# Unrolling TensorE's second step and reordering the first step of a local attention and MLP kernel

**Profile.** The page is one execution under the profiler, slowest core; times in us unless marked ns, Lnnn a source line. Parts: engine busy times, 40 slices in busy tenths (PEclk is TensorE's granted clock), DMA queues, the critical chain, the costliest instruction groups (busy, mean ns, idle before and its releaser), DMA issues.

```text
span 1165.9 us, 32356 instructions
## 1 busy us (share of the span) xinstructions
PE 1145.4 (98%) x13348; PEld 1133.2 (97%) x13348; DVE 902.6 (77%) x1165; ACT 768.9 (66%) x842; POOL 119.3 (10%) x74
## 2 busy tenths in 40 slices
PE   6899999999999999999999999999999999999998
PEld 5789999999999999999999999999999999999998
DVE  7877777987777977778877778877779777779744
ACT  5557666677666667666766666776666676667674
POOL 1001111011111011111011110011110111110111
PEclk9989999999999999999999999999999999999999
DMA  7001110111100111101111101111101111001000
GB/s 221 10 31 52 51 51 13 38 51 51 51 29 26 47 51 51 51 17 34 51 51 51 51 13 38 51 51 51 49 16 38 51 51 51 26 26 50 14 15 28
DMA packets 18508, 51.06 MB, mean 44 GB/s; under 512 B 2242, under 2 KB 9793, under 8 KB 18493
## 3 DMA queue, kind: packets, MB, share of 16 engines
q1 hardware_dynamic: 18373, 50.57, 12.9%
q10 hardware_dynamic: 120, 0.28, 0.1%
HBM read 38.25 MB, written 12.58 MB: 44 GB/s over the span
## 4 chain that ended last, share of the span: by engine, by line
PE 94%; DVE 1%; ACT 0%; issue 0%; DVEq 0%
PE hp L738 46%; PE op L760 44%; PE op L767 3%; PE hp L669 1%; DVE g_lo L569 0%; PE hp L675 0%; ACT r L360 0%; DVE g_hi L562 0%; DVE out_sb L585 0%; DVE out_sums L581 0%; ACT r L364 0%; DVE wo L533 0%; DVE xT L548 0%; DVE xT L538 0%; ACT xT L338 0%
## 5 line engine op out<-in xcount | busy, mean ns | idle before, releaser
L760 PE MATMUL op<-wo,g_hi 64*128 64x384 f32 x4096 | 618.1, 357 | 3.0 <-DVE g_lo L569 1.9
L767 PE MATMUL op<-wo,g_lo 64*128 64x192 f32 x4096 | 596.7, 247 | 0.0
L760 PEld LDWEIGHTS op<-wo,g_hi 64*128 64x128 f32 x4096 | 570.8, 184 | 5.0 <-DVE g_lo L569 2.3
L767 PEld LDWEIGHTS op<-wo,g_lo 64*128 64x128 f32 x4096 | 568.4, 188 | 0.2
L738 PE MATMUL hp<-xT,w_hi 64*128 64x512 f32 x3072 | 538.3, 392 | 5.7 <-DVE wo L533 5.2
L360 ACT ACTIVATE r<-hp 128x1024 f32<-128x1024 f32 x256 | 257.5, 1018 | 349.4 <-PE hp L738 342.8
L738 PEld LDWEIGHTS hp<-xT,w_hi 64*128 64x128 f32 x3072 | 395.9, 185 | 12.5 <-issue 5.5
L738 PE MATMUL hp<-xT,w_lo 64*128 64x512 f32 x1536 | 397.3, 392 | 0.0
L569 DVE TENSOR_TENSOR g_lo<-r,g_hi 128x1024 fp32r<-128x1024 f32 x256 | 313.3, 1224 | 41.6 <-ACT g_hi L371 34.7
L364 ACT ACTIVATE r<-r 128x1024 f32<-128x1024 f32 x256 | 271.0, 1059 | 6.1
L738 PEld LDWEIGHTS hp<-xT,w_lo 64*128 64x128 f32 x1536 | 237.8, 185 | 2.6
(11 more groups left out here) (49 smaller groups left out, 285.8 us busy)
## 6 DMA issues: line engine op xcount, KB each, us to landing
x_in<-in_x SPq DMA_DIRECT2D x30, 960.0 KB, 4.9
out<-out_sb SPq DMA_DIRECT2D x31, 384.0 KB, 2.3
w_in<-in_weight_gen SPq DMA_DIRECT2D x32, 112.0 KB, 2.0
wo_raw<-in_moe_w_out SPq DMA_DIRECT2D x4, 384.0 KB, 6.4
w_raw<-in_moe_w_in SPq DMA_DIRECT2D x4, 256.0 KB, 5.8
x_in<-in_x SPq DMA_DIRECT2D x1, 768.0 KB, 6.1
w_raw<-in_moe_w_in SPq DMA_DIRECT2D x8, 64.0 KB, 5.7
x_in<-in_x SPq DMA_DIRECT2D x1, 384.0 KB, 4.2
```

The lines of the kernel that those rows point to most:

```text
L760: nc.tensor.matmul(op[:, t, 0:2 * D], g_hi[rows[h], g % 2, j, t * P:(t + 1) * P], wo[rows[h], k, :, :].rearrange("p a d -> p (a d)"), star ...
L767: mm = nc.tensor.matmul(op[:, t, 0:D], g_lo[rows[h], g % 2, j, t * P:(t + 1) * P], wo[rows[h], k, 0, :], start=False, stop=(k == FT - 1 an ...
```

**Old kernel.**

| what | value |
|---|---|
| median of 3 runs | 1168.19 us (1167.51 to 1356.44) |
| profiled execution | 1167.85 us, span 1165.9 us |
| TensorE matmuls busy (PE) | 1145.4 us, 98% |
| TensorE weight loads busy (PEld) | 1133.2 us, 97% |
| VectorE busy (DVE) | 902.6 us, 77% |
| ScalarE busy (ACT) | 768.9 us, 66% |
| GpSimd busy (POOL) | 119.3 us, 10% |
| chain that ended last | PE 94%, DVE 1% |

**Reference program.**

```python
def attn(x, weight_gen):                 # x (4, 4096, 192), weight_gen (4, 4096, 8, 7)
    w = exp(weight_gen - max over the 7 taps)
    w = w / (sum(w) + 1e-9)
    x_pad = x with 6 zero rows before each sequence
    out[s, h, :] = sum over k of w[s, h, k] * x_pad[s + k, h, :]   # 8 heads of 24 columns
    return out

def moe(x, w_in, w_out, s, b):           # 16384 tokens, w_in 192x2048, w_out 2048x192
    r = maximum(x @ w_in, 0)
    g = s * (r * r) + b
    return g @ w_out
```

**Patch.** TensorE's second step (`step(1)`) is taken out of the loop, which now runs from 2, and is written out. The wait for all four groups of `wo_lo_ready`, which stood between the first step and the second, is gone; in the second step the wait for the last group stands ahead of the `second_product` that uses it. In the first step, the column sums of group 1 move among the transposes, those of group 2 stand after the first group's first product, and the wait for the bias stands inside the first `second_product`, ahead of its third and fourth tiles. VectorE rounds pair 0 itself, and ScalarE rounds pairs 3 and 5 (`hi_of_odd_g`), in the first step alone. VectorE's, ScalarE's and the loads' order changes accordingly.

```diff
@@ loads @@
             load_wo(0)
+            load_wo(1)
             sp.wait_ge(w_shifted, 1)
             load_w(1)
             load_w1(1)
-            load_wo(1)
+            load_wo(2)
             load_first_x(1)
             load_halo(sp, 1, ((1, 120), (121, 7)))
-            load_wo(2)
             load_wo(3)
@@ ScalarE @@
+            def hi_of_odd_g(q):
+
+                act.wait_ge(square_done, q + 1)
+                if q >= 4:
+                    act.wait_ge(g_used, q // 2 - 1)
+                nc.scalar.activation(g_hi[:, q // 2 % 2, PAIR:GROUP, :], r[:, 1, :].rearrange("p (f n) -> p f n", f=PAIR),
+                                     ACT.Copy).then_inc(g_hi_odd_ready, 1)
...
-                    if q % 2 == 0:
+                    if q % 2 == 0 and not (first and q == 0):
                         hi_of_g(i, q, first)
+                    if first and q in (3, 5):
+                        hi_of_odd_g(q)
                     if first and q == 1:
                         hi_of_w1(2)
-                    if first and q == 2:
                         hi_of_wo(2)
...
             hi_of_wo(0)
-            hi_of_w1(1)
+            hi_of_wo(1)
             hi_of_attn_a(0, first=True)
             first_hi_of_attn_b()
-            hi_of_wo(1)
+            hi_of_w1(1)
@@ VectorE @@
                 if q % 2:
-                    nc.vector.tensor_copy(g_hi[:, buf, tiles, :], pair).then_inc(g_hi_odd_ready, 1)
+                    if not rounded:
+                        nc.vector.tensor_copy(g_hi[:, buf, tiles, :], pair).then_inc(g_hi_odd_ready, 1)
                     dve.wait_ge(g_hi_odd_ready, i * NG + q // 2 + 1)
-                elif last_pair:
+                elif own_rounding:
...
-                split_g(0, 0, True)
+                split_g(0, 0, True, own_rounding=True)
+                taps(1, 1, range(1, 2), FETCH, halo=True)
                 split_g(0, 1, True)
                 bias_of_colsum()
+                lo_of_w1(2)
                 lo_of_wo(1)
-                lo_of_w1(2)
-                taps(1, 1, range(1, 5), FETCH, halo=True)
+                taps(1, 1, range(2, 5), FETCH, halo=True)
                 split_g(0, 2, True)
-                split_g(0, 3, True)
+                split_g(0, 3, True, rounded=True)
+                lo_of_w1(3)
                 lo_of_wo(2)
-                lo_of_w1(3)
                 taps(1, 1, range(5, K), FETCH, halo=True)
                 split_g(0, 4)
-                split_g(0, 5)
+                split_g(0, 5, rounded=True)
@@ TensorE @@
-                if first:
+                if first or split_now:
                     pe.wait_ge(wo_lo_ready, g + 1)
...
+                    if first and g == 0 and n == 1:
+                        pe.wait_ge(bias_ready, 1)
...
                     if first and g == 0:
-                        column_sums(1)
+                        column_sums(2)
                     if g > 0:
                         if first and g == 1:
-                            column_sums(2)
                             column_sums(3)
-                            pe.wait_ge(bias_ready, 1)
...
-                        second_product(i - 1, NG - 1)
+                        second_product(i - 1, NG - 1, split_now=second)
...
                 if k == 3:
                     column_sums(0)
+                if k == 2:
+                    column_sums(1)
             step(0, first=True)
-            pe.wait_ge(wo_lo_ready, NG)
-            with pe.Fori(1, STEPS - 1) as i:
+            step(1, second=True)
+            with pe.Fori(2, STEPS - 1) as i:
                 step(i)
```

More of the change, by code:

```diff
@@ L552, in lo_of_attn, with split_g @@
                 nc.vector.tensor_copy(xT2[D2:P, 1, :], xT2[0:D2, 1, :].bitcast(F32)).then_inc(t_lo_both_ready, 1)
-            def split_g(i, q, first=False, last_pair=False):
+            def split_g(i, q, first=False, own_rounding=False, rounded=False):
                 n = i * PAIRS + q
@@ L656, in _ @@
             step(STEPS - 1, 0, 0, last=True)
-            split_g(STEPS - 1, PAIRS - 2, last_pair=True)
+            split_g(STEPS - 1, PAIRS - 2, own_rounding=True)
             split_g(STEPS - 1, PAIRS - 1)
@@ L742, in first_product, with second_product @@
                         mm.then_inc(h_ready, 1)
-            def second_product(i, g, first=False, last=False, transposes_next=False):
+            def second_product(i, g, first=False, last=False, transposes_next=False, split_now=False):
                 n_before = i * NG + g
-                if first:
+                if first or split_now:
                     pe.wait_ge(wo_lo_ready, g + 1)
@@ L786, in column_sums, with step @@
                     mm.then_inc(colsum_ready, 1)
-            def step(i, first=False, last=False):
+            def step(i, first=False, second=False, last=False):
                 for g in range(NG):
```

**Forecast.** TensorE, busy 98% of the span, was taken as the bound; 7.4 us from the wait between the steps plus 1.0 us from the first step made 8.4 us: 1168.2 - 8.4 = 1159.8 us, range 1157 to 1165 us.

**Effect.** Faster: a run takes 0.73% less time than it did.

The changed kernel takes 1158.91 us (median of 4 runs, 1158.40 to 1159.53). The ratio to the kernel before is 0.9927, with a 95% interval of 0.9914 to 0.9940: it is faster by 0.73%, 8.5 us. The medians of this comparison, 1168.17 us for the kernel before, are 9.3 us apart. One of the four runs of the kernel before took 1356.44 us, and the ratio leaves it out. The profiled execution took 1159.53 us and has a span of 1157.6 us, 8.3 us less than before.

The account below looks back on a forecast made before the run.

Parts of the forecast that it names:

- the hole between the steps: Between TensorE's first and second steps: moving the wait behind the first product fills 5.24 us idle at full clock, saving 7.4 us.
- The short wait that is left: Ahead of the second step's second product: 1 us or so of idle time stays, and the clock isn't expected to fall.
- The other side of the forecast: First step, short wait and loop entry: starving, clock falls and 2 to 3 us of instruction loading eat the gain; 1169 us.
- The starving of TensorE in the first step: First step: rewritten loads and ScalarE's later rounding leave TensorE without work for some 3 us, and its clock falls.
- The first step: End of VectorE's first step, and with it the last remainder of w_out, comes 1 to 1.5 us earlier.
- 1.2 us of column sums moved ahead and saved behind: TensorE's first step: group 1's sums delay the first product by about 1.2 us but are missing behind it, so even.
- two casts less on VectorE: VectorE's first step: two casts of 0.69 us vanish in front of remainders for which TensorE waits.
- a wait for the bias gone: First step: the bias no longer holds the first tiles; no size of its own given.

**Why the prediction was right.**

**The main cause: the hole between the steps.** The forecast said that TensorE stands 5.24 us for a remainder which its next product doesn't use, then runs that product at half clock, and that putting the product into the hole saves 7.4 us. That held. The kernel before with only the wait moved took 1160.02 us against 1167.32 us, 7.3 us less (6.7 us by the ratio of 0.9943, 4.8 to 8.6 us by its interval), and the changed kernel with only the wait put back took 1165.21 us, so only 2.1 us of the gain were left. In the changed kernel's trace the second product behind the hole starts 67.03 - 59.01 = 8.0 us earlier, and the first step's earlier end gives only 0.65 us of that (its last remainder of w_out, and its last matmul as well, come 0.65 us earlier).

**The two parts of the hole.** Idle time went from 5.24 to 0.79 us, which is 4.4 us. The rest is the clock: the product in the hole took 7.08 us at a granted clock of 0.50 (1.2 GHz) for most of it, and its like takes 4.16 us at 1.00. That this is due to TensorE's standing still was shown by a run and not only read from the trace: with the wait kept, and filled by 46 matmuls whose result nobody reads, the clock stayed at 1.00, the product took 4.24 us, and the kernel took 1165.49 us against 1167.49 us, ratio 0.9981 [0.9972, 0.9991]. The price varies between traces: 7.08 us in the kernel before, 6.53 us with the wait put back, 6.26 us with the step written out alone, so 2.1 to 2.9 us. The Trainium skill, "TensorE: Matmul & The Clock Gate", in "What's actually happening", puts it so that "the default state is throttled, and activity releases the throttle"; by that rule, the trace agrees: 0.50 behind 5.24 us of idle time, 1.00 behind the same stretch filled.

**The short wait that is left doesn't cost the clock.** That was forecast without proof. The 0.79 us at 59 us left the granted clock at 1.00 in the changed kernel, and so did the 0.80 us in the trace of the kernel with the wait moved alone. It isn't a safe rule, though: in the changed kernel with the rounding of two pairs put back on VectorE, waits of 0.65 and 0.95 us in the first step, 1.8 us apart, were followed by a clock of 0.50 and a loss of 1.57 us. That kernel took 1162.35 to 1162.99 us in three runs and 1159.92 us, at a mean clock of 1.000, in a fourth. The same pair of waits with 0.65 and 0.23 us, in the changed kernel, was not followed by a fall.

**The unrolling costs nothing, and gives nothing, that can be measured.** The other side of the forecast had 2 to 3 us for instruction loading. The step written out alone, with the wait left in place, took 1166.64 us against 1167.32 us, ratio 0.9997 [0.9988, 1.0007], so a cost above 0.8 us is ruled out. The starving of TensorE in the first step that went with it, some 3 us, didn't come either: its waits in that step got shorter.

**The first step was mis-sized twice, in opposite directions.** The forecast said 1 to 1.5 us: 1.2 us of column sums moved ahead and saved behind, two casts less on VectorE, and a wait for the bias gone. Its sum then took 1.0 us of that.

- It is too small for what the order does. Compared like for like, with the first column sums taking 1.36 us in both, the changed order with the old wait has the last remainder of w_out at 57.38 us instead of 59.60, 2.2 us earlier, and the kernel takes 2.1 us less. On TensorE the waits for the bias and the remainders in the first step fell from 2.85 to 0.88 us. The term that the forecast didn't count is VectorE's own idle time. Before, it stood 1.79 us for ScalarE's rounding of the first pair and 1.56 us for the last column sums; in the new order it stands 0.44 and 0.21 us at the places that took their stead. That is 2.7 us, of which the later start takes back 1.3, and the casts (two gone, one added, since VectorE now rounds the first pair) give 0.7: 2.1 us. This split is a count from two traces; no run took the reordering apart into its parts, but for the two casts.
- The profiled execution of the changed kernel shows only 0.65 us (58.95 against 59.60), since its first product started 17.86 - 15.12 = 2.7 us later and not 1.2. The first column sums took 2.53 us there and 1.36 us before. This is no effect of the change: four other kernels whose program is the same as before's up to there had 1.36, 2.43, 2.17 and 2.54 us for them. The medians should mix quick and slow starts in both kernels alike, which is likely but not shown.

The two parts add up to the whole within the noise: by the medians 7.3 us for the wait and 2.1 us for the rest are 9.4 us, against 9.3 us between the changed kernel and the one before; by the ratios 6.65 and 2.0 us are 8.6 us, against 8.5. The forecast's 8.4 us came out this close partly by luck: the clock's price in the trace it read was at the high end of its spread, while the first step's gain was taken too low.

**What to carry to other kernels.**

Look at what a wait stands in front of, and not only at what it waits for: a wait for the last of several inputs belongs in front of the first instruction that reads it. Price a hole on TensorE as the idle time plus what the matmuls behind it lose at half clock, which was here half as much again, and read both from the trace. When the order on a helper engine changes, count its idle times that vanish along with the instructions that are saved; here, by the count from the traces, they were the larger part.

**What the hardware showed beyond that.**

- The moment at which TensorE gets fast at the start of the kernel isn't fixed. The same 16 matmuls, at about 11.5 us and after the same work, took 1.36 us in three traces and 2.17 to 2.67 us in five, and everything behind them in the first step shifts by up to 1.3 us. The granted clock is shown as 1.00 there in all of them, so it is the pace of the matmuls that tells: eight transposes take 0.25 us from 11.2 us on in the earliest trace, and still 0.42 us at 14.9 us in the latest. The Trainium skill, "TensorE: Matmul & The Clock Gate", in "What's actually happening", says that this point varies by 500 ns either way, with where in a free-running count the first matmul lands. The traces agree that it varies, but here by about 4 us, so that figure doesn't hold for this kernel.
- With two casts put back on VectorE, the clock fell although TensorE had been idle only 0.65 us and 0.95 us, with 0.8 us of work between. In the kernel before, 0.36 and 0.95 us at the same place left it alone.
- Matmuls that add nothing made a kernel faster: 46 of them, 5.3 us of work in a wait of about that length, gave 2.0 us; 92 of them, which outlasted the wait by 5 us, cost 2.6 us.
